# Attention and a feed-forward layer: two head pairs in one slot beside layer 1, and a longer lead of layer 1

## The edit

Layer 1 gets tiles 2 to 4 ahead of pair 6, behind the scores of pair 7. Then each quad has one slot instead of two: scores of the next quad's first pair, products with v of both pairs of this quad, tails, tail scores, scores of the next quad's second pair, and then layer-1 tiles (`FIRST_ENDS`, `ENDS` are now by quad). The last score tiles of an odd pair go to the two PSUM banks of the products with v, and both products are scaled before either is split. The loads, ScalarE's and VectorE's order follow. The number of matmuls stays the same, and GpSimd's own program is untouched.

```diff
 EARLY = 2
-FIRST_ENDS = (4, 6, 9, 11, 13, 16)
-ENDS = (3, 5, 8, 11, 13, 16)
-assert len(ENDS) == len(FIRST_ENDS) == PAIRS and ENDS[-1] == FIRST_ENDS[-1] == JT
+AHEAD = 5
+FIRST_ENDS = (9, 13, 16)
+ENDS = (5, 10, 16)
+assert len(ENDS) == len(FIRST_ENDS) == QUADS and ENDS[-1] == FIRST_ENDS[-1] == JT
...
-        def tiles_beside(batch, c):
-            ends = FIRST_ENDS if batch == 0 else ENDS
-            first = EARLY if batch == 0 else 0
-            return range(ends[c - 1] if c else first, ends[c])
-        def first_tiles(batch):
-            return [tiles_beside(batch, c).start for c in range(PAIRS) if (batch + 1) * PAIRS + c + 1 < ALL] if batch < B - 1 else []
+        def tiles_beside(quad):
+            batch, c = divmod(quad, QUADS)
+            ends = FIRST_ENDS if batch == 1 else ENDS
+            first = AHEAD if batch == 1 else 0
+            return batch - 1, range(ends[c - 1] if c else first, ends[c])
+        def slot_of(batch, j):
+            for quad in range((batch + 1) * QUADS, min((batch + 2) * QUADS, B * QUADS - 1)):
+                if tiles_beside(quad)[1].start == j:
+                    return quad
+            return None
...
+        def x_of(p):
+            return turned if p > PAIRS and p % 2 else xt
...
-            for p in range(PAIRS, ALL):
-                batch, c = divmod(p, PAIRS)
-                if p + 2 < ALL:
-                    load_v(p + 2)
-                if p + 3 < ALL:
-                    load_qk(p + 3)
-                if batch == 1 and c < 4:
-                    for piece in range(10 + 4 * c, min(14 + 4 * c, PIECES)):
+            load_qk(PAIRS + 3)
+            for piece in range(CT + 4, CT + 8):
+                load_w_in(piece)
+            load_v(PAIRS + 2)
+            load_qk(PAIRS + 4)
+            for j in range(AHEAD):
+                store_hidden(j)
+                if j >= EARLY:
+                    for piece in range(CT + 8 + 2 * (j - EARLY), CT + 10 + 2 * (j - EARLY)):
                         load_w_in(piece)
-                if p == PAIRS:
-                    for j in range(EARLY):
-                        store_hidden(j)
-                for j in tiles_beside(batch - 1, c):
-                    store_hidden((batch - 1) * JT + j)
+            for quad in range(QUADS, B * QUADS):
+                batch, tiles = tiles_beside(quad)
+                for p in (2 * quad + 3, 2 * quad + 4):
+                    if p < ALL:
+                        load_v(p)
+                for p in (2 * quad + 5, 2 * quad + 6):
+                    if p < ALL:
+                        load_qk(p)
+                for j in tiles:
+                    store_hidden(batch * JT + j)
+                    if quad == QUADS:
+                        nth = CT + 14 + 2 * (j - AHEAD)
+                        for piece in range(nth, min(nth + 2, PIECES)):
+                            load_w_in(piece)
...
-                elif p % 2:
-                    pe.wait_ge(tails_read, tails_group(p - 1))
-            def free_hidden(p):
-                batch, c = divmod(p - 1, PAIRS)
-                pe.wait_ge(relu_done, (batch - 1) * JT + tiles_beside(batch - 1, c).start)
+            def free_for_last(p):
+                if p % 2:
+                    pe.wait_ge(x_done, p - 1)
+                else:
+                    batch, tiles = tiles_beside(p // 2 - 1)
+                    pe.wait_ge(relu_done, batch * JT + tiles.start)
+            def scores_of(p):
+                bank = G1 + 2 if p % 2 else G1
+                if p < SPLIT:
+                    first_scores(p)
+                    free_for_last(p)
+                    last_scores(p, bank)
+                else:
+                    first_split_scores(p)
+                    free_for_last(p)
+                    last_split_scores(p, bank)
...
+                if p >= PAIRS:
+                    pe.wait_ge(last_read, last_group(p - p % 2 + 1))
...
-                if c == 0 and j in first_tiles(batch):
-                    pe.wait_ge(last_read, last_group((batch + 1) * PAIRS + first_tiles(batch).index(j) + 1))
+                if c == 0 and slot_of(batch, j) is not None:
+                    pe.wait_ge(tails_read, tails_group(2 * slot_of(batch, j) + 2))
...
-            for j in range(2):
+            for j in range(EARLY):
                 hidden_chunk(0, CT * j + CT - 1)
-            for p in range(PAIRS, ALL):
-                batch, c = divmod(p, PAIRS)
-                if p + 1 < SPLIT:
-                    first_scores(p + 1)
-                    free_hidden(p + 1)
-                    last_scores(p + 1, G1)
-                elif p + 1 < ALL:
-                    first_split_scores(p + 1)
-                    free_hidden(p + 1)
-                    last_split_scores(p + 1, G1)
+            scores_of(PAIRS + 1)
+            for j in range(EARLY, AHEAD):
+                for c in range(CT):
+                    hidden_chunk(0, CT * j + c)
+            for quad in range(QUADS, B * QUADS):
+                p = 2 * quad
+                follows = quad + 1 < B * QUADS
+                if follows:
+                    scores_of(p + 2)
                 values(p)
-                if p % 2:
-                    tail_values(p - 1, 2)
-                    if p + 1 < ALL:
-                        pe.wait_ge(first_read, first_group(p + 1))
-                        tail_scores((p + 1) // 2, 2)
-                for j in tiles_beside(batch - 1, c):
-                    for c_in in range(CT):
-                        hidden_chunk(batch - 1, CT * j + c_in)
+                values(p + 1)
+                tail_values(p, 2)
+                if follows:
+                    pe.wait_ge(last_read, last_group(p + 2))
+                    tail_scores(quad + 1, G1)
+                    scores_of(p + 3)
+                batch, tiles = tiles_beside(quad)
+                for j in tiles:
+                    for c in range(CT):
+                        hidden_chunk(batch, CT * j + c)
...
-                    nc.scalar.activation(e[:, tile:tile + 2, :], hid[:, :, 0:S], ACT.Tanh, scale=tanh_scale
+                    source = pv if p % 2 else hid
+                    nc.scalar.activation(e[:, tile:tile + 2, :], source[:, :, 0:S], ACT.Tanh, scale=tanh_scale
                                          ).then_inc(last_read, 1)
...
-                nc.scalar.activation(e[:, G1:G1 + 2, :], scores[:, 2:G1, 0:S], ACT.Tanh, scale=tanh_scale
+                nc.scalar.activation(e[:, G1:G1 + 2, :], hid[:, :, 0:S], ACT.Tanh, scale=tanh_scale
...
-            for p in range(PAIRS, ALL):
-                batch, c = divmod(p, PAIRS)
-                if p + 1 < ALL:
-                    first_tanh(p + 1)
-                    last_tanh(p + 1)
-                    if SPLIT <= p + 2 < ALL:
-                        split_high(p + 2)
-                    exponential(p + 1, 0)
-                    if p % 2:
-                        tails_tanh(p + 1)
-                    exponential(p + 1, 1)
-                for j in tiles_beside(batch - 1, c):
-                    rectify((batch - 1) * JT + j)
+            first_tanh(PAIRS + 1)
+            last_tanh(PAIRS + 1)
+            exponential(PAIRS + 1, 0)
+            exponential(PAIRS + 1, 1)
+            split_high(PAIRS + 2)
+            for j in range(EARLY, AHEAD):
+                rectify(j)
+            split_high(PAIRS + 3)
+            for quad in range(QUADS, B * QUADS):
+                p = 2 * quad
+                follows = quad + 1 < B * QUADS
+                batch, tiles = tiles_beside(quad)
+                if SPLIT <= p + 4 < ALL:
+                    split_high(p + 4)
+                if follows:
+                    first_tanh(p + 2)
+                    last_tanh(p + 2)
+                    tails_tanh(p + 2)
+                    exponential(p + 2, 0)
+                    exponential(p + 2, 1)
+                    first_tanh(p + 3)
+                    last_tanh(p + 3)
+                rectify(batch * JT + tiles[0])
+                if follows:
+                    exponential(p + 3, 0)
+                    exponential(p + 3, 1)
+                rectify(batch * JT + tiles[1])
+                if SPLIT <= p + 5 < ALL:
+                    split_high(p + 5)
+                for j in tiles[2:]:
+                    rectify(batch * JT + j)
...
-                reach(dve, x_lo_done, p)
-                nc.vector.tensor_tensor(xt[:], pv_out(p), r_sum[:, p % 2, :], ALU.mult).then_inc(x_done, 1)
+                reach(dve, x_lo_done, p if p <= PAIRS else p - 1)
+                nc.vector.tensor_tensor(x_of(p)[:], pv_out(p), r_sum[:, p % 2, :], ALU.mult).then_inc(x_done, 1)
...
-            def scale_pair(p):
+            def scale_two(p):
                 scale(p)
-                x_high(p)
-                x_low(p)
+                scale(p + 1)
+                for n in range(2):
+                    x_high(p + n)
+                    x_low(p + n)
+            def sums_of(p):
+                add_first_e(p)
```

(41 more changed lines are left out.)

## The computation

```python
# q, k, v: (4, 12, 448, 64) float32;  cap = 30
scores = matmul(q, k.T) / sqrt(64)
scores = cap * tanh(scores / cap)
attn = exp(scores - max);  attn = attn / (sum(attn) + 1e-09)
x = matmul(attn, v)                  # as (1792 tokens, 768)
h = x @ w_in                         # (1792, 2048), "layer 1"
g = s * max(h, 0) ** 2 + b
y = g @ w_out                        # (1792, 768), "layer 2"
```

## Baseline

| | before |
|---|---|
| device time, median of 3 | 619.89 us (618.86 to 758.1) |
| profiled execution: its time / its span | 619.69 us / 617.9 us |
| PE busy | 611.7 us (99%) |
| DVE, ACT, POOL busy | 322.0, 290.5, 50.5 us |
| granted TensorE clock | 1.00 in every stretch |
| DVE busy, 60 to 100 us | 37.88 of 40 us |
| DVE busy, 150 to 200 us | 31.53 of 50 us |
| share of PE in the chain that ended last | 93% |

### One profiled run, no edit

The page is one execution under the profiler, slowest core; times in us unless marked ns, Lnnn a source line. Parts: engine busy times, 40 slices in busy tenths (PEclk is TensorE's granted clock), DMA queues, the critical chain, the costliest instruction groups (busy, mean ns, idle before and its releaser), DMA issues.

```text
span 617.9 us, 8317 instructions
## 1 busy us (share of the span) xinstructions
PE 611.7 (99%) x3218; PEld 483.9 (78%) x3218; DVE 322.0 (52%) x549; ACT 290.5 (47%) x330; POOL 50.5 (8%) x47
## 2 busy tenths in 40 slices
PE   8999999999999999999999999999999999999998
PEld 4335667777787877787779999999888888888998
DVE  4986999975585575585544222223622233221431
ACT  7985776775666676667524222223411232112320
POOL 0114966200000000000000000000000000000000
PEclk9999999999999999999999999999999999999999
DMA  8432445322222222231114221131622233111501
GB/s 298 137 122 59 137 159 174 110 73 92 87 78 88 92 73 92 88 91 43 46 57 147 59 68 52 51 114 41 191 70 68 55 125 112 49 44 36 163 1 65
DMA packets 32103, 57.27 MB, mean 93 GB/s; under 512 B 3584, under 2 KB 18240, under 8 KB 32064
## 3 DMA queue, kind: packets, MB, share of 16 engines
q1 hardware_dynamic: 32064, 56.74, 29.0%
HBM read 40.21 MB, written 16.52 MB: 92 GB/s over the span
## 4 chain that ended last, share of the span: by engine, by line
PE 93%; DVE 2%; ACT 2%; issue 1%; DMA 1%; SPq 0%; ACTq 0%; DVEq 0%
PE banks L527 13%; PE banks L529 13%; PE banks L528 13%; PE banks L539 12%; PE banks L541 12%; PE banks L540 12%; PE banks L472 8%; PE banks L428 5%; PE banks L494 2%; PE banks L452 1%; DMA work<-w_in 1%; PE banks L374 1%; DVE e_sum L800 1%; ACT e L702 1%; ACT e L679 1%
## 5 line engine op out<-in xcount | busy, mean ns | idle before, releaser
L527 PE MATMUL banks<-x_hi,w_hi 128*128 128x448 f32 x384 | 142.6, 371 | 0.0
L529 PE MATMUL banks<-x_hi,w_lo 128*128 128x448 f32 x384 | 140.4, 366 | 0.0
L528 PE MATMUL banks<-x_lo,w_hi 128*128 128x448 f32 x384 | 140.3, 365 | 0.0
L540 PE MATMUL banks<-x_lo,w_hi 128*128 128x512 f32 (+2 forms) x384 | 139.4, 363 | 0.0
L539 PE MATMUL banks<-x_hi,w_hi 128*128 128x512 f32 (+2 forms) x384 | 139.4, 363 | 0.0
L541 PE MATMUL banks<-x_hi,w_lo 128*128 128x512 f32 (+2 forms) x384 | 139.4, 363 | 0.0
L723 ACT ACTIVATE x_hi<-e,beside 128x512 fp32r<-128x512 f32 (+1 forms) x48 | 36.2, 763 | 112.6 <-PE banks L541 112.6
L527 PEld LDWEIGHTS banks<-x_hi,w_hi 128*128 128x128 f32 x384 | 72.1, 188 | 20.3 <-issue 14.0
L904 DVE TENSOR_TENSOR x_lo<-e_sum,x_hi 128x512 fp32r<-128x512 f32 (+1 forms) x48 | 30.0, 626 | 98.8 <-ACT x_hi L723 97.6
L541 PEld LDWEIGHTS banks<-x_hi,w_lo 128*128 128x128 f32 x384 | 72.1, 188 | 9.0
L539 PEld LDWEIGHTS banks<-x_hi,w_hi 128*128 128x128 f32 x384 | 72.1, 188 | 8.9
(11 more groups left out here) (72 smaller groups left out, 595.9 us busy)
## 6 DMA issues: line engine op xcount, KB each, us to landing
hidden_scratch<-hidden_sb SPq DMA_DIRECT2D x48, 224.0 KB, 1.9
beside<-q_k SPq DMA_DIRECT2D x23, 448.0 KB, 3.9
e<-hidden_scratch SPq DMA_DIRECT2D x32, 256.0 KB, 2.7
e<-w_out SPq DMA_DIRECT2D x16, 384.0 KB, 3.1
work<-w_in SPq DMA_DIRECT2D x22, 256.0 KB, 5.5
v_sb<-v SPq DMA_DIRECT2D x24, 192.0 KB, 2.8
y_t<-beside SPq DMA_DIRECT2D x10, 256.0 KB, 2.9
e<-hidden_scratch SPq DMA_DIRECT2D x16, 160.0 KB, 2.2
```

What stands on the lines that cost most here:

```text
L527: nc.tensor.matmul(out, w_hi[:, j, w], x_hi[:, batch % 2, c, :], start=c == 0, stop=False)
L528: nc.tensor.matmul(out, w_hi[:, j, w], x_lo[:, batch % 2, c, :], start=False, stop=False)
L529: last = nc.tensor.matmul(out, w_lo[:, j, w], x_hi[:, batch % 2, c, :], start=False, stop=c == CT - 1)
L540: nc.tensor.matmul(out, w_hi[:, j, w], ring(x_lo, n), start=False, stop=False)
```

## A guess before measuring

The prediction took TensorE to bound the kernel where the change acts. Its terms summed to 619.9 - 2.4 (gain) + 4.5 (waits) = 622.0 us; it forecast 621.6 us, between 617.6 and 625.6.

## Timing with the edit

Slower: a run takes 0.68% more time than it did.

The changed kernel takes 623.85 us (median of six, 622.26 to 625.03) against 619.75 us: ratio 1.0068, 95% interval 1.0048 to 1.0088. It is 0.7% slower. The ratio leaves out one execution of the kernel before (758.1 us) that fell in a slower state of the chip; the other five have a median of 619.6 us.

A forecast was written before the change was run, and what follows sets the result against it.

The forecast's parts named there:

- The step on pair 8: At pair 8's scores, TensorE waits about 3.2 us for VectorE's split, behind pair 7's sums and pair 6's inversion.
- The step on the second slot: In the second slot, VectorE, almost full until 110 us, lags and odd scores wait for the scaling: another 1.3 us.
- The rival on the tail scores: Tanh of the first pair late for tail scores: nine slots lose up to 0.5 us each, time near 626 us.
- The gain: Between layer 1 and attention, each quad saves one return (0.19 us) and one entry (estimated 0.1 us): 2.4 us in all.

## Afterwards

### Why the prediction was right and where it was off

**The direction was right, and the time fell inside the range, 2.3 us above the forecast.** 621.6 us was forecast, 617.6 to 625.6 as the range, and 623.85 measured, against 619.75 before. The forecast's own sum gives 622.0; nothing is said for the 0.4 us between.

**The main cause.** The change saves 2.9 us in the merged slots and loses more in two ways of about the same size: TensorE starts the scores of pair 8 2.7 us late, because VectorE splits that pair's operands only behind an inversion, and the last block of layer 1 runs at a slower pace, with 720 more products at 206.7 instead of 202.7 ns, 2.9 us. Two smaller costs come on top, 0.5 us for a piece of w_in and some 0.8 us for a lower clock behind the wait. The experiments bear out both main costs. The table gives the medians and, from the traces, the time from the block of layer 1 that begins at 56 us (the last ahead of pair 7's scores) to the last 448-column product, which holds all that the change touches:

| kernel | median | that stretch |
|---|---|---|
| before | 619.62 and 619.75 us | 385.3 us |
| changed | 624.19 | 388.5 (lower clock: 390.0) |
| changed, pair 8 split ahead of the inversion | 622.34 | 387.5 |
| changed, one small product added ahead of the last block | 621.26 | 386.0 |
| changed, both | 619.57 | 384.9 |
| changed, both, and scaling ahead of the second split | 618.46 | 384.2 |

With both edits the kernel is level with the kernel before (ratio 0.9997), and the two are worth together (3.6 us of the stretch) what they are worth alone (1.0 and 2.5). So these two, with what hangs on them, are the whole of the slowdown. The wait did not simply go: of its 2.7 us, 1.7 came back in two waits further on.

**The step on pair 8** said that TensorE would want the scores of pair 8 at 74.8 us and wait about 3.2 us, because VectorE does the sums of pair 7 and the inversion of pair 6 first. The mechanism was right, and so was VectorE's part: its sums ended at 72.4 us (72.5 forecast) and its split at 78.0 (77.6 to 78.5 forecast). TensorE wanted the scores at 75.4 and started 2.7 us late. The 0.5 us less are the late start of tile 4 ahead of it, which the forecast did not have: two costs that partly hide each other.

**The step on the second slot** said that odd scores would wait 1.3 us there for the scaling, as VectorE lags. In the changed kernel there is no such wait: 2.7 us of standing still at pair 8 gave VectorE time to catch up. Only when that wait was taken away did waits of 0.94 and 0.41 us appear, in the first and the second slot. Two waits on one engine's lag had been added up, where the first pays for the second.

**The rival on the tail scores** had nine slots lose up to 0.5 us each to a late tanh. It did not happen: the list of TensorE's waits has none there, and seven slots behind the first take 10.66 to 10.71 us from the last layer-1 product ahead of them to the first one behind.

**The gain** was sized at 2.4 us, from 0.19 us for each return to layer 1 and an estimated 0.1 for each entry to attention, and came out at 2.9, by subtraction. The Trainium skill, in "TensorEngine Tiling (Array Packing)", section "Key Properties", states that changing the tiling mode drains TensorE. The trace agrees that a change costs something, with 0.31 us from the first to the second layer-1 product behind attention and 0.20 between later ones. It does not show that the change of mode alone is the reason, since the first product behind the wait at 71.57 us, with no change of mode, is 0.28 us ahead of its second.

**What failed** is the sentence that the change "can win only what TensorE loses in passing from layer 1 to attention and back, and it can lose where a reordered engine delivers late". It left out that equal products can have another pace. Starts of 448-column products are 202.7 or 206.7 ns apart, a block keeps its pace, and after the change 720 more of them are slow: 2.9 us. The Trainium skill, in "TensorE: Matmul & The Clock Gate", section "Wait — 56ns, not 53.3ns?", gives the start-to-start time of warm back-to-back matmuls as the columns over 2.4 GHz plus about 2.5 ns; for 448 columns I estimate 189.2 ns by it. The traces here show 202.7 and 206.7, so for these products the measurement decides, and there are two values, not one.

**Two smaller things were not in the sum.** The low part of the twelfth piece of w_in came 0.47 us late for tile 4. And TensorE's clock fell to its lower level behind the wait in about half of the executions. When the changed kernel was run again, the granted clock was 0.81 between 80 and 85 us, pairs of score products started 0.37 us apart instead of 0.20, and 1.5 us were lost by the next block of layer 1. Of the 20 timed executions of kernels with the 2.65 us wait, 11 had a mean clock of 0.997; of the 34 of the edited kernels without it, none was under 0.999. Three of the six executions behind the 623.85 us were of that kind (624.59 to 625.03 us; the others 622.26 to 623.11, with a median of 623.07), which lifts the median by some 0.8 us. With the 3.3 us from 619.75 to 623.07 that makes the 4.1 measured.

**How much of it was luck.** The terms that the forecast names, with the sizes that they turned out to have, are a gain of 2.9 and one wait of 2.7 us: 619.75 - 2.9 + 2.7 = 619.6 us, level with the kernel before. That the kernel came out clearly slower, and inside a range of 8 us, is mostly the work of costs that the forecast did not have. With the pace of the last block put right alone, executions at full clock took 619.83 to 620.39 us, about 0.5 us more than the kernel before.

**What stays open** is why a block takes on one pace or the other. It is fixed for a program (the same three blocks in two executions), it moves when only VectorE's order changes, and the added product turned the last block of the changed kernel but no block of the kernel before. One sign shows at once which it will be: in all eight traces, in blocks of nine products and more, the second product starts about 0.31 us behind the first, and the third 200 or 201 ns behind the second where the block is slow, and 195 to 199 or 202 to 204 ns where it is fast. What in TensorE this is was not shown.

### What to carry to other kernels

When work is moved ahead on one engine, follow its program order on the others down to the first operand it needs: here VectorE's split stood behind an inversion that nobody needed yet, and moving one line took a wait of 2.7 us away, though 1.7 of it came back in later waits. Do not add up waits that come from one engine's lag, because the first gives it time. And when the bound engine is 99% busy before and after, compare the distance between starts of equal instructions block by block: 2% of pace over 700 products was as large as the wait, and stood in no list of waits.

### What the runs showed of the hardware

- 448-column fp32r products start 202.7 or 206.7 ns apart at a granted clock of 1.00. The pace holds for a block, up to 684 products long, and is taken on at its entry: the step to the third product tells which it is. Products of 512 columns start 226.7 ns apart and those of 320 columns 146.7 ns apart, in both kernels.
- In the changed kernel, a float32 product of 64 columns with ones, ahead of the last block, turned it from the slow pace to the fast: the kernel did more and took 2.7 us less in executions at a granted clock of 1.00. In the kernel before, where that block was fast, it changed nothing.
- Behind 2.65 us without work TensorE's clock fell to its lower level in 11 of 20 executions (0.85 from 75 to 80 us and 0.81 from 80 to 85 in the one that was traced), which cost 1.5 us in that trace and 1.7 to 2.2 us between the medians of the two kinds of execution (624.72 and 623.07 us in the changed kernel, 622.41 and 620.17 with the added product).
- VectorE's 128x896 additions took 1.09 us while GpSimd stood still and 1.31 to 2.19 us between 60 and 93 us, where GpSimd splits w_in. The Trainium skill, in "Advanced Engine Details and Errata", section "GPSIMD Details", states that GpSimd shares a read and a write interface with VectorE and conflicts with its instructions with two SBUF inputs; these rows agree. Not always is it VectorE that loses: its split at 68.56 us in the kernel before took 1.05 us beside GpSimd, and GpSimd's own subtraction, begun at 68.59, then took 2.18 us where the shortest of them took 1.28.
